# Bucketed attention: eight hash matmuls a pair in place of twelve, with the partial sums joined by ScalarE and VectorE

### Which function is being tuned?

```python
q_bits = (np.einsum('bhsd,dk->bhsk', q, proj) > 0).astype(np.int64)   # proj: 64 x 6
k_bits = (np.einsum('bhsd,dk->bhsk', k, proj) > 0).astype(np.int64)
q_bucket = np.sum(q_bits * powers, axis=-1)
k_bucket = np.sum(k_bits * powers, axis=-1)
mask = q_bucket[:, :, :, None] == k_bucket[:, :, None, :]
scores = scale * np.matmul(q, k.transpose(0, 1, 3, 2))
scores = np.where(mask, scores, -1000000000.0)
scores = scores - np.max(scores, axis=-1, keepdims=True)
attn = np.exp(scores)
attn = attn / (np.sum(attn, axis=-1, keepdims=True) + 1e-09)
return np.matmul(attn, v).astype(np.float32)
```

### What does the change do?

For pairs 3 to 8 (`i` from 2, `SPLIT_SUMS`), the high and the low plane stand side by side in one stationary operand of 128 columns (`plane_both`, one for q and one for k), so that one matmul gives both partial sums, in different halves of the partitions. The hash sums of q and of k get a PSUM slot each: four matmuls for q in the middle of the step, four for k at its end, in place of twelve at its end. The product of the low plane with the low half is now part of the sum. Because the parts lie in different partitions, ScalarE copies the low plane's sums to an SBUF tile, VectorE adds the others to it, and the comparison with the threshold reads that tile in the following step. The tile is `q_raw`, so the next load of q waits for the comparison. GpSimd prepares q ahead of k. In the steps with the sum of q the copy of the product with v stands ahead of an exponential.

```diff
         for u in range(STEPS):
-            ring += [(v, j) for v, j in ((u + 1, 2), (u + 2, 0), (u + 2, 1)) if v < STEPS]
+            tiles = [(v, j) for v, j in ((u + 1, 2), (u + 2, 0), (u + 2, 1)) if v < STEPS]
             if u % 4 == 0 and u // 4 + 1 < PAIRS:
-                ring.append(("bits", u // 4 + 1))
+                if u // 4 + 1 >= SPLIT_SUMS:
+                    tiles.insert(1, ("q bits", u // 4 + 1))
+                tiles.append(("bits", u // 4 + 1))
+            ring += tiles
...
+            def join_planes():
+
+                gp.wait_ge(plane_hi_done, 1)
+                gp.wait_ge(plane_lo_done, 1)
+                for side in range(2):
+                    here, other = (slice(64 * half, 64 * half + 64) for half in (side, 1 - side))
+                    for part, columns in ((plane_hi, here), (plane_lo, other)):
+                        gp.tensor_scalar(plane_both[side][:, columns], f32(part[:, side, here]), 1.0, 1.0,
+                                         ALU.mult, ALU.mult).then_inc(planes_joined, 1)
...
+            def copy_low_sums(i, side):
+
+                name = ("q bits", "bits")[side]
+                r = place[name, i]
+                act.wait_ge(slot_full, r + 1)
+                act.activation(halves(bit_sum[64 * side:64 * side + 64, :]), slot_rows(r, 1 - side),
+                               ACT.Copy).then_inc(low_sums_copied, 1)
...
                 turned_hi(u, 0)
                 turned_hi(u, 1)
+                if ("q bits", u // 4 + 1) in place and u % 4 == 1:
+                    copy_low_sums(u // 4 + 1, 1)
                 if u + 1 < STEPS:
                     exp_tile(u + 1, 1)
                 turned_hi(u, 2)
                 turned_hi(u, 3)
-                if u == STEPS - 2:
+                sums = ("q bits", u // 4 + 1) in place and u % 4 == 0
+                if sums:
+                    copy_low_sums(u // 4 + 1, 0)
+                if sums or u == STEPS - 2:
                     copy_pv(u - 1)
                 if u + 1 < STEPS:
                     exp_tile(u + 1, 2)
-                if u >= 1 and u < STEPS - 2:
+                if u >= 1 and u < STEPS - 2 and not sums:
                     copy_pv(u - 1)
...
+            def add_sums(i, side):
+
+                r = place[("q bits", "bits")[side], i]
+                rows = slice(64 * side, 64 * side + 64)
+                dve.wait_ge(slot_full, r + 1)
+                dve.wait_ge(low_sums_copied, 2 * (i - SPLIT_SUMS) + side + 1)
+                dve.tensor_tensor(halves(bit_sum[rows, :]), slot_rows(r, side), halves(bit_sum[rows, :]),
+                                  ALU.add).then_inc(slot_taken, 1)
+
+            def split_bits(i):
+
+                dve.wait_ge(slot_taken, place["bits", i] + 1)
+                for s in range(2):
+                    dve.wait_ge(masks_in[s], MASKS * i)
+                dve.tensor_scalar(bits[:], bit_sum[:], bit_low[:, 0:1], bit_size[:, 0:1], ALU.is_gt,
+                                  ALU.mult).then_inc(bits_done, 1)
...
                 turned_lo(u, 0)
                 turned_lo(u, 1)
+                sums = ("q bits", u // 4 + 1) in place and u % 4 == 1
+                if sums:
+                    add_sums(u // 4 + 1, 1)
                 if u + 1 < STEPS:
                     clamp(u + 1, 2)
+                if sums:
+                    split_bits(u // 4 + 1)
...
                 turned_lo(u, 2)
                 turned_lo(u, 3)
+                if ("q bits", u // 4 + 1) in place and u % 4 == 0:
+                    add_sums(u // 4 + 1, 0)
                 if u + 2 < STEPS:
                     clamp(u + 2, 0)
...
+            def joined_sums(i, side):
+
+                r = place[("q bits", "bits")[side], i]
+                pe.wait_ge(slot_taken, slot_free(r))
+                parts = ((q_hi, q_rounded), (q_lo, q_prepared)) if side == 0 else ((k_hi, k_rounded), (k_lo, k_prepared))
+                for m, (source, ready) in enumerate(parts):
+                    pe.wait_ge(ready, i + 1)
+                    for c in range(2):
+                        mm = pe.matmul(slot(r)[:, c, :], plane_both[side][:], source[:, c * HQ:(c + 1) * HQ],
+                                       start=(m == 0), stop=(m == 1))
+                mm.then_inc(slot_full, 1)
...
                 if u + 1 < STEPS:
                     scores(u + 1, 2)
+                if ("q bits", u // 4 + 1) in place and u % 4 == 0:
+                    if u // 4 + 1 == SPLIT_SUMS:
+                        pe.wait_ge(planes_joined, 4)
+                    joined_sums(u // 4 + 1, 0)
                 turn(u, 2)
...
                 if u + 2 < STEPS:
                     scores(u + 2, 1)
-                if ("bits", u // 4 + 1) in place and u % 4 == 0:
+                if ("q bits", u // 4 + 1) in place and u % 4 == 0:
+                    joined_sums(u // 4 + 1, 1)
+                elif ("bits", u // 4 + 1) in place and u % 4 == 0:
                     bit_sums(u // 4 + 1)
```

More of the change, by code:

```diff
@@ L148, in build @@
             rec_wide = sb("rec_wide", [P, S], F32, att)
-            plane = sb("plane", [P, 8, 32], F32, att)
             plane_hi = sb("plane_hi", [P, 2, P], F32R, att)
             plane_lo = sb("plane_lo", [P, 2, P], F32R, att)
+            plane_both = [sb(f"plane_both{side}", [P, P], F32R, att) for side in range(2)]
             proj_raw = sb("proj_raw", [P, P], F32, att)
-            plane_sign = rec_wide[:, 0:2 * P].rearrange("p (a c) -> p a c", a=8)
+            plane_sign, plane = (rec_wide[:, 2 * P * n:2 * P * (n + 1)].rearrange("p (a c) -> p a c", a=8) for n in range(2))
+            bit_sum = q_raw
         wb_hi = sb("wb_hi", [P, FB // 2 * 2 * DM], F32R)
@@ L271, in w_of @@
             return w[f // (FB // 2)]
+        SPLIT_SUMS = 2
         ring = [("bits", 0)] + [(0, j) for j in range(QT)] + [(1, 0), (1, 1)]
         for u in range(STEPS):
-            ring += [(v, j) for v, j in ((u + 1, 2), (u + 2, 0), (u + 2, 1)) if v < STEPS]
+            tiles = [(v, j) for v, j in ((u + 1, 2), (u + 2, 0), (u + 2, 1)) if v < STEPS]
             if u % 4 == 0 and u // 4 + 1 < PAIRS:
-                ring.append(("bits", u // 4 + 1))
+                if u // 4 + 1 >= SPLIT_SUMS:
+                    tiles.insert(1, ("q bits", u // 4 + 1))
+                tiles.append(("bits", u // 4 + 1))
+            ring += tiles
         place = {item: r for r, item in enumerate(ring)}
@@ L289, in slot_free, with slot_rows @@
             return 0 if r < 2 or r == THIRD else 2 if r == THIRD + 2 else r - 1
+        def slot_rows(r, half):
+            return slot(r)[64 * half:64 * half + 64]
         def turned(m):
@@ L313, in build @@
         plane_lo_done = sem("plane_lo_done")
+        planes_joined = sem("planes_joined")
+        low_sums_copied = sem("low_sums_copied")
+        bits_done = sem("bits_done")
         low_step = sem("low_step")
@@ L447, in move_masks @@
             def move_masks(i, s):
-                sp.wait_ge(slot_taken, place["bits", i] + 1)
+                if i < SPLIT_SUMS:
+                    sp.wait_ge(slot_taken, place["bits", i] + 1)
+                else:
+                    sp.wait_ge(bits_done, i - SPLIT_SUMS + 1)
                 for dst, side in ((q_lomask, 0), (k_himask, 1)):
@@ L685, in prepare_qk, with round_k, round_q, low_k @@
                     gp.wait_ge(ops_in[s], MOVES * i)
+                if i < SPLIT_SUMS:
+                    round_k(i)
+                    round_q(i)
+                    low_k(i)
+                    low_q(i)
+                else:
+                    round_q(i)
+                    low_q(i)
+                    round_k(i)
+                    low_k(i)
+            def round_k(i):
                 gp.wait_ge(k_in, 16 * (i + 1))
                 gp.tensor_scalar(k_hi[:], k_raw[:], 1.0, 1.0, ALU.mult, ALU.mult).then_inc(k_rounded, 1)
+            def round_q(i):
                 gp.wait_ge(q_in, 16 * (i + 1))
                 gp.tensor_scalar(q_hi[:], q_raw[:], -SCALE, 1.0, ALU.mult, ALU.mult).then_inc(q_rounded, 1)
+            def low_k(i):
                 gp.wait_ge(k_rounded, i + 1)
                 gp.tensor_tensor(k_lo[:], k_raw[:], f32(k_hi[:]), ALU.subtract).then_inc(k_prepared, 1)
+            def low_q(i):
                 gp.wait_ge(q_rounded, i + 1)
@@ L730, in _ @@
             prepare_v(0)
+            join_planes()
             prepare_qk(1)
@@ L1301, in _ @@
                     clamp(u + 2, 1)
-                if ("bits", u // 4 + 1) in place and u % 4 == 0:
+                if ("bits", u // 4 + 1) in place and u % 4 == 0 and u // 4 + 1 < SPLIT_SUMS:
                     bucket_bits(u // 4 + 1)
```

### Where does the old version spend its time?

How to read it: one execution, slowest core, us unless ns; L and a number is a source line. 1 busy time by engine, 2 the same in 40 slices (tenths; PEclk the granted TensorE clock), 3 DMA queues, 4 the chain that set the end, 5 groups by cost and what they waited for, 6 DMA issues and landing times. The chain is left out here.

```text
span 878.8 us, 14369 instructions
## 1 busy us (share of the span) xinstructions
PE 870.3 (99%) x5055; PEld 779.2 (89%) x5055; DVE 499.2 (57%) x991; ACT 327.9 (37%) x744; POOL 531.4 (60%) x653
## 2 busy tenths in 40 slices
PE   8999999999999999999999999999999999999998
PEld 7999999999888888899999999999999998888886
DVE  7988898889677841323233423243323333977763
ACT  6888888888411111111122122111111221333332
POOL 7378765563597439952049982079962189897700
PEclk9999999999999999999999999999999999999999
DMA  7787668743349863154043164051362323000001
GB/s 206 181 217 182 166 180 219 191 128 95 95 153 330 283 248 111 61 228 168 13 169 98 57 231 180 16 200 62 124 243 90 119 97 132 13 25 13 25 24 48
DMA packets 54878, 119.08 MB, mean 136 GB/s; under 512 B 7088, under 2 KB 28208, under 8 KB 52248
## 3 DMA queue, kind: packets, MB, share of 16 engines
q1 hardware_dynamic: 48424, 74.52, 28.8%
q10 hardware_dynamic: 6384, 43.65, 13.6%
HBM read 76.12 MB, written 18.51 MB: 108 GB/s over the span
## 5 line engine op out<-in xcount | busy, mean ns | idle before, releaser
L1110 ACT ACTIVATE g_hi<-c_even 128x512 fp32r<-128x512 f32 x36 | 22.8, 633 | 240.4 <-DVE c_even L1374 240.4
L1240 DVE TENSOR_TENSOR pt_lo<-bank,pt_hi 128x384 fp32r<-128x384 f32 x192 | 97.6, 549 | 4.7 <-ACT pt_hi L993 4.7
L1233 DVE TENSOR_SCALAR_CACHE_REDUCE masked<-bank 128x768 f32<-128x768 f32 x96 | 91.6, 956 | 13.8 <-PE bank L1570 7.4
L993 ACT ACTIVATE pt_hi<-bank 128x384 fp32r<-128x384 f32 x192 | 84.1, 491 | 28.3 <-PE bank L1581 28.3
L984 ACT ACTIVATE prob<-masked,row_min 128x768 f32<-128x768 f32 x96 | 90.1, 939 | 8.7 <-issue 5.3
L1368 DVE TENSOR_TENSOR c_odd<-bank,c_odd 128x256 f32<-128x256 f32 x36 | 15.3, 425 | 126.7 <-PE bank L1685 126.7
L766 POOL TENSOR_SCALAR wa_hi<-w_raw 128x512 fp32r<-128x512 f32 (+1 forms) x32 | 19.8, 620 | 105.9 <-PE bank L1685 80.5
L1581 PE MATMUL bank<-ident,prob 128*128 128x128 f32 x576 | 79.3, 272 | 1.2 <-DVE pt_lo L1240 0.8
L1664 PE MATMUL bank<-g_hi,wa_hi 128*128 128x512 f32 x192 | 75.2, 391 | 0.0
L1664 PE MATMUL bank<-g_hi,wb_hi 128*128 128x512 f32 x192 | 75.2, 391 | 0.0
L1665 PE MATMUL bank<-g_lo,wa_hi 128*128 128x512 f32 x192 | 75.1, 391 | 0.0
(11 more groups left out here) (304 smaller groups left out, 2574.8 us busy)
## 6 DMA issues: line engine op xcount, KB each, us to landing
x_all<-x_rows ACTq DMA_DIRECT2D x9, 2560.0 KB, 8.6
w_raw<-weights_in SPq DMA_DIRECT2D x72, 256.0 KB, 2.9
q_hihi<-q_hi SPq DMA_DIRECT2D x30, 192.0 KB, 4.3
x_all<-x_rows ACTq DMA_DIRECT2D x5, 1024.0 KB, 11.4
x_rows<-x_all SPq DMA_DIRECT2D x18, 256.0 KB, 4.2
w_raw<-weights_in SPq DMA_DIRECT2D x8, 512.0 KB, 6.7
t_rows<-form_tail SPq DMA_DIRECT2D x8, 512.0 KB, 5.1
form_tail<-x_rows ACTq DMA_DIRECT2D x4, 1024.0 KB, 11.3
```

The lines of the kernel that those rows point to most:

```text
L993: act.activation(pt_hi[:, m % PT, :], turned(m), ACT.Copy).then_inc(pt_hi_done, 1)
L1233: dve.tensor_scalar(halves(masked[k % 3][:]), slot(r), CLAMP, None, ALU.min, ALU.min, accum_out=row_min[:, k % 3:k % 3 + 1]).then_inc(slot ...
L1240: dve.tensor_tensor(pt_lo[:, m % PT, :], turned(m), f32(pt_hi[:, m % PT, :]), ALU.subtract).then_inc(pt_lo_done, 1)
```

### What were the times without the change?

| What | Before |
|---|---|
| time, median of 3 runs | 880.9 us (880.68 to 881.09) |
| the profiled execution's own time | 880.6 us |
| its span in the trace | 878.8 us |
| TensorE busy in the span | 870.3 us, 99% |
| VectorE, ScalarE, GpSimd busy | 499.2, 327.9, 531.4 us |
| busy from 110 to 140 us (30 us of attention): TensorE, VectorE, ScalarE, GpSimd | 30.00, 26.58, 25.05, 19.83 us |
| granted clock of TensorE there | 1.00 |
| last hash comparison of VectorE starts at | 187.4 us |

### Faster or slower?

New time over old: 1.0188, so slower.

The changed kernel took 897.49 us (median of four runs, 895.54 to 900.62) against 880.95 us before (880.68 to 881.09): a ratio of 1.0188, 95% interval 1.0176 to 1.0201. It is slower by 16.5 us, and the prediction of 881.0 us (877.5 to 884.0) missed it.

A forecast was written before the change was run, and what follows sets the result against it. TensorE was taken to set attention's pace, only just, with VectorE nearly full. Per pair -0.70 + 0.75 us, about nothing; +0.3 us over six pairs, giving 881.0 us, range 877.5 to 884.0.

The forecast's parts named there:

- GpSimd's low half of q: In attention's changed pairs, needed four microseconds sooner; named as coming late only in the slower case, not in the sum.
- The gain: In attention's hash matmuls, four of twelve removed: 0.70 us a pair, 4.2 us over six pairs, all on the path.
- The comparison: VectorE's hash comparison, now reading SBUF at about 0.73 us; with one sum 1.7 us in one step, TensorE waiting about 0.75.
- The slack of VectorE: In attention's steady stretch, VectorE may run some 0.8 us late with its low halves before TensorE stops.
- the way to the slower side: ScalarE's copies delay high halves 0.4 us, q's low half late: 0.5 us a pair, 884 us; slower by over 0.2%: 0.27.
- ScalarE's copies: Two 64x768 copies, 0.84 us each; in the step before the comparison's, copy and sum should just be absorbed by matmuls.

### Why was the prediction wrong?

**The main cause.** TensorE lost its unbroken run to two results that came late. The first is VectorE's hash comparison, which in four of the six changed pairs was held up by a GpSimd instruction and took 1.61 to 2.29 us in place of 0.68 us; TensorE waited 10.1 us in all behind it, 4.8 us more than it would without the hold-up. The second is GpSimd's low half of q: in three pairs it was not there when the hash sum of q, moved four microseconds forward, wanted it (2.0 us in all). With GpSimd held back until the comparison was done and its work on the low half of q cut to one column, the changed kernel fell from 897.5 us to 884.6 us: 12.9 us of the 16.5 us lost. Holding GpSimd back alone gave 894.5 us, and cutting its work on the low half of q alone 891.7 us (the second leaves out work that the result needs, so it is a test and not a remedy). The two overlap: where one wait goes, TensorE sooner meets the other; with the hold-up gone the waits for q rose from 2.0 to 5.5 us. Which of them weighs more is not settled, since the intervals of the two single edits (1.0124 to 1.0178, and 1.0096 to 1.0165) overlap.

**The gain: right in kind, too large.** Four matmuls fewer a pair were forecast to give 4.2 us. With this alone done the kernel took 878.55 us, 2.3 us less than before by the ratio of the means and 3.0 us by the medians. TensorE waited 1.4 us for GpSimd's low half of q in that kernel. The other matmuls' time had hidden that GpSimd was close behind.

**The comparison: the step that failed first.** The prediction gave TensorE a wait of 0.75 us a pair behind one sum and the comparison, 4.5 us for six pairs. It priced the comparison at 0.73 us from a VectorE instruction of the same shape at the start of the kernel. Not held up it took 0.68 us, so the row was right; the place was not. The wait came to 1.7 us a pair in the profiled run (10.1 us for six). The old comparison read PSUM and took 1.08 us in each of the pairs from 1 to 8. The new one reads SBUF, and in four of six pairs it met GpSimd's addition on the attention output, a 1.8 us instruction, and ended 0.41 us after it. Made to start first, it took 0.68 us every time. In two other kernels where its row starts 0.19 to 0.43 us ahead of GpSimd's, it took 0.68 us too, and GpSimd's addition 1.93 to 2.18 us. In the longest case of the changed kernel its row starts 0.07 us ahead (113.54 and 113.61 us) and it is the one held up, so starts as close as that do not tell from the rows who goes first. The Trainium skill, "SBUF — State Buffer", section "Who interferes with whom", says that a one-input VectorE instruction in a two-port mode and a GpSimd instruction exclude each other on a shared port pair, the first to start keeping it for its whole length. The trace agrees: 2.29 us behind a GpSimd instruction of 1.81 us, GpSimd's next one at 2.02 us where it takes 1.85 us otherwise, and the reverse case above. No run here shows the mode itself. That page read beside the diff would have warned.

**The slack of VectorE: right.** The wait behind the sum and the comparison was forecast at 0.75 us a pair, from a slack of 0.8 us. With no hold-up it was 0.87 to 0.89 us. This term alone would have cancelled the gain, as forecast (5.3 us for six pairs against 4.2 forecast and 2.3 to 3.0 measured).

**GpSimd's low half of q: seen, and left out of the sum.** The prediction named it only as the way to the slower side, within 0.5 us a pair together with ScalarE's delay, and put it at nothing in the sum. The waits for it came to 2.0 us in the profiled run of the changed kernel, one of them 1.48 us, and to 5.5 us once the comparison was not held up. The rows allowed a sum. Before, GpSimd had the low half at 101.5 us and TensorE wanted it at 104.8 us: 3.3 us to spare. The change asks for it 4.3 us sooner: 22.7 us (101.83 - 79.18) after the start of the step with the comparison, in place of 27.0 us (104.81 - 77.82). Doing q first gives back 2.5 us (GpSimd needs 3.6 us to the low half, in place of 6.2 us). So 1.5 us would be left, if nothing else moved. But GpSimd, which waits for the moves of the operands, began 20.4 us (99.61 - 79.18) after that start in place of 17.5 us (95.35 - 77.82). These 2.9 us turn 1.5 us to spare into a wait of 1.4 us, and 1.48 us is what the trace shows. The first and the last of these moves, in the changed kernel and then in the kernel before, with the last one's size and its time from issue to landing:

```profile
88.86 0.53 SPq L446 DMA_DIRECT2D q_lomask<-q_lo  x1
92.79 1.90 SPq L446 DMA_DIRECT2D k_hilo<-k_lo  x1
k_hilo<-k_lo SPq DMA_DIRECT2D x1, 192.0 KB, 6.6
...
86.38 0.53 SPq L433 DMA_DIRECT2D q_lomask<-q_lo  x1
90.08 1.76 SPq L433 DMA_DIRECT2D k_hilo<-k_lo  x1
k_hilo<-k_lo SPq DMA_DIRECT2D x1, 192.0 KB, 5.0
```

The last move was issued 1.3 us later after the start of the step (13.6 in place of 12.3 us), and it took 1.6 us longer to land. The code issues the moves when TensorE has done the scores that read the old operands, so TensorE's own stop of 0.87 us in this pair is most of the 1.3 us. The longer landing comes after loads of raw q and k on the same queue, which wait for the comparison and were issued 2.4 us later than before; that they are its reason was not tested. By the code every stop of TensorE thus delays the next moves and the next q; no run separates how much that adds.

**ScalarE's copies: not absorbed once the rest is gone.** They were to be "just absorbed" in the step. With VectorE's and GpSimd's added work all but removed, the kernel still took 882.6 us with the copies whole and 877.8 us with them one column wide: 4.8 us, 0.8 us a pair. ScalarE then copied the product with v late, and TensorE stood 0.53 to 0.57 us a pair for it. The prediction set the copy against 0.7 us of matmuls more in the step and did not follow what stands behind it in ScalarE's order. In the changed kernel itself no wait for that copy is recorded, so this error shows only behind the others.

**The clock.** The prediction had none of it. In the profiled run of the changed kernel the granted clock of TensorE fell to the 1.2 GHz level for 3 to 4 us after a stop of 2.48 us, and after one of 2.01 us likewise (0.55 and 0.59 in the next two stretches of 2 us), though not after one of 2.04 us (1.00). In the four runs of the changed kernel the mean granted clock was 0.992 to 0.998, and the run at 0.992 was the slowest, 900.6 us; before, it was 1.0. The Trainium skill, "TensorE: Matmul & The Clock Gate", section "What's actually happening", names the same two levels and ties them to how busy TensorE has been. The trace agrees on the levels: 0.50 from 148 to 150 us, and 1.00 away from such stops. So a wait costs more than its own length. How much can be estimated from the busy and idle time of TensorE in the profiled spans, since these three kernels run the same 5031 matmuls:

| Kernel | Span | TensorE busy | TensorE idle |
|---|---|---|---|
| changed | 893.7 us | 872.9 us | 20.8 us |
| GpSimd held back | 891.6 us | 871.4 us | 20.2 us |
| held back, and its low half of q cut to one column | 882.8 us | 869.0 us | 13.8 us |

The third ran at a granted clock of 1.00. Of the 10.9 us between it and the changed kernel, 7.0 us are idle time and 3.9 us are longer matmuls: by this estimate the slower clock is over a third. Of the 8.8 us between the second and the third, 2.4 us are longer matmuls and 6.4 us idle time, 5.5 us of it the waits for q. The kernel before, with 24 matmuls more, was busy for 870.3 us and idle for 8.5 us.

**The account, in medians:** from 880.95 us, all savings and nearly none of the new work 877.8; ScalarE's copies +4.8 (882.6); VectorE's sums and comparison, not held up, +2.0 (884.6); comparison held up and q late, together, +12.9 (897.5 us). Each step is what that kernel showed in this order; in another order the shares would differ. The kernels ran on different chips, on which the kernel before took 880.8 to 881.2 us, so a step is good to some 0.5 us.

### What carries over to other kernels?

Where one engine runs without a gap, look for the results that it would meet next if it were a little faster, and give each its slack in microseconds from the rows (finished at, wanted at), before work is moved forward or added on the other engines. Price an instruction for the place where it will stand: a VectorE instruction that moves from PSUM to SBUF operands can come to wait for GpSimd, and the profile shows that as a long busy time and not as idle time. Small additions on engines with 11 to 16% to spare are not free when another engine waits for what is queued behind them.

### What did the runs show of the hardware?

- A VectorE comparison of 128x768 from SBUF to SBUF takes 0.68 us, against 1.08 us from PSUM, but 1.61 to 2.29 us when a GpSimd instruction of 1.8 us is ahead of it; the wait is counted as busy. With the comparison 0.19 to 0.43 us ahead, the GpSimd instruction took 1.93 to 2.18 us instead. A clamp with an accumulator out of PSUM and the subtractions with one input from PSUM kept their lengths (0.94 to 0.96 and 0.50 to 0.56 us over the whole changed kernel) beside the same GpSimd instructions.
- After a single stop of TensorE of 2.0 to 2.5 us, in a stretch where it was otherwise nearly always busy, its granted clock fell for the next 3 to 4 us in four of six cases: after 2.48 and 2.01 us in the changed kernel, after 2.13 us with GpSimd held back, and after 2.31 us with only the low half of q cut. It did not after 2.04 us in the changed kernel, nor after 2.12 us with the sums one column wide. Six stops of 0.9 us, one in every 28 us, left the clock at 1.00 in all five runs of the kernel with both edits to GpSimd's work.
